# Expert blocks: turned rows through DRAM and VectorE transposes instead of TensorE transposes

### What is the reference?

```python
x = attention(q, k, v, s)                  # 4 x 8 heads, 576 tokens, 64 wide, with a learned decay bias
x = x as (2304 tokens, 512)
# experts: 8 experts, each token goes to its best two (top2, weights by softmax of the two)
for e in range(8):
    for k in range(2):
        mask = top2[:, k] == e
        h = np.maximum(x[mask] @ w1[e], 0.0)          # 512 -> 1024
        out[mask] += top2_w[mask, k, None] * (h @ w2[e])   # 1024 -> 512
# gated layer: 512 -> 1536 -> 512
out = (sigmoid(x @ w_gate) * (x @ w_val)) @ w_out
```

### What was edited?

- GpSimd gathers all blocks ahead into a ring of 8 row tiles, SyncE stores each tile sorted in DRAM (`sorted_d`), and ScalarE reads it back (4 DMAs a block) with its 32-column groups placed on the partition quadrants. VectorE turns all 32x32 squares of that tile in one transpose. The first two blocks are still turned by TensorE.
- The relu result is turned by 16 VectorE transposes a block, each moving 32 rows of 256 columns from one quadrant to another.
- The weights are loaded by quadrant, so that their rows match that order of the inner dimension.
- The second product runs two blocks behind the first, not one.
- Low halves of the rows are made by VectorE; the splitting of the weights of experts 1 to 7 and of the gate and value weights moves from VectorE to GpSimd, after or between its gathers.
- Expert loads: the w1 part waits for the first products of the expert that leaves the slot, the w2 part for its second products.

```diff
+RING = 8
+AHEAD = 10
+QUADS = P // 32
...
 # SyncE
-            sp.wait_ge(xs_loaded, 32)
-            load_expert(1, 1, parts)
+            for j in range(2, 6):
+                store_rows(j)
+            load_quads(1, parts[0], (0, 1))
+            store_rows(6)
+            store_rows(7)
+            load_quads(1, parts[0], (2, 3))
+            store_rows(8)
+            store_rows(9)
+            load_quads(1, parts[1], (0, 1))
+            load_quads(1, parts[1], (2, 3))
...
+            for j in range(AHEAD, BLOCKS):
+                store_rows(j)
...
             for e in range(2, E):
-                sp.wait_ge(y_made, n + 1)
-                sp.wait_ge(w_split, W_CHUNKS * (e - 1))
-                load_expert(e, e % 2, parts)
+                sp.wait_ge(h_made, n)
+                for quads in ((0, 1), (2, 3)):
+                    load_quads(e, parts[0], quads)
+                sp.wait_ge(y_made, n + 1)
+                for quads in ((0, 1), (2, 3)):
+                    load_quads(e, parts[1], quads)
...
 # GpSimd
-            with pool.Fori(1, BLOCKS - 2) as i_:
-                rows_low(i_ + 1)
-                gather(i_ + 2)
-                hidden_low(i_)
+            def split_expert(e):
+                slot = e % 2
+                for n in range(W_CHUNKS):
+                    cols = slice(W_CHUNK * n, W_CHUNK * (n + 1))
+                    source, high, low = raw[slot][:, cols], WX[:, slot, 0, cols], WX[:, slot, 1, cols]
+                    pool.wait_ge((w1_loaded if n < W1_CHUNKS else w2_loaded)[slot], 16 * QUADS * (e // 2 + 1))
+                    nc.gpsimd.tensor_copy(high, source).then_inc(w_high, 1)
+                    pool.wait_ge(w_high, 16 + W_CHUNKS * (e - 1) + n + 1)
+                    nc.gpsimd.tensor_tensor(low, source, high.bitcast(F32), ALU.subtract).then_inc(w_split, 1)
+
+            for j in range(RING):
+                gather(j)
+            told_sorted(2)
+            told_sorted(3)
+            for j in range(RING, AHEAD):
+                pool.wait_ge(xs_turned, j - RING + 1)
+                gather(j)
+            for j in range(4, RING):
+                told_sorted(j)
+            split_expert(1)
+            for j in range(AHEAD, BLOCKS):
+                if j >= 2 * RING:
+                    told_sorted(j - RING)
+                gather(j)
+            for j in range(BLOCKS - RING, BLOCKS):
+                told_sorted(j)
+            for e in range(2, E):
+                split_expert(e)
...
 # ScalarE
+            def load_x(i):
+                act.wait_ge(x_sorted, i - 1)
+                at_least(act, xq_turned, i - 2)
+                for q_ in range(QUADS):
+                    act.dma_start(xq[32 * q_:32 * q_ + 32, :].rearrange("p (a n) -> p a n", a=QUADS),
+                                  sorted_d.rearrange("(i a p) n -> i p a n", a=QUADS, p=32)
+                                  [i, :, :, P * q_:P * q_ + P]).then_inc(xq_loaded, 16)
...
+            def iteration(i):
+                hidden_high(i - 2)
+                if not (isinstance(i, int) and i == 2):
+                    block_out(i - 3)
+                if not (isinstance(i, int) and i + 2 >= BLOCKS):
+                    load_x(i + 2)
+                if not (isinstance(i, int) and i + 1 >= BLOCKS):
+                    block_in(i + 1)
+                hidden_out(i)
...
 # VectorE
+            def turn_h(i):
+                dve.wait_ge(h_copied, i + 1)
+                at_least(dve, hTl_done, PARTS * i)
+                for a_ in range(QUADS):
+                    for q_ in range(QUADS):
+                        last = nc.vector.transpose(
+                            hTraw[32 * q_:32 * q_ + 32, :].rearrange("p (c t) -> p c t", c=FC)[:, :, 32 * a_:32 * a_ + 32],
+                            hs[32 * a_:32 * a_ + 32, F // QUADS * q_:F // QUADS * (q_ + 1)]
+                            .rearrange("p (c k) -> p c k", c=FC))
+                    last.then_inc(h_turned, 1)
+
+            def iteration(i):
+                hidden_low(i - 2)
+                turn_h(i - 1)
+                if not (isinstance(i, int) and i + 1 >= BLOCKS):
+                    turn_rows_in(i + 1)
+                    rows_low(i + 1)
...
 # TensorE
-            with pe.Fori(1, BLOCKS - 1) as i_:
-                block_hidden(i_)
-                block_in(i_ + 1)
-                block_out(i_ - 1)
-                block_turned(i_)
+            block_hidden(0)
+            block_hidden(1, (hsTh, hsTl), PC)
+            block_hidden(2)
+            block_out(0)
+            with pe.Fori(3, BLOCKS) as i_:
+                block_hidden(i_)
+                block_out(i_ - 2)
```

More of the change, by code:

```diff
@@ L251, in program @@
         WGl = g("WGl", [P, DC, F2], F32R)
+        WVl_at = g.at
         WVl = g("WVl", [P, DC, F2], F32R)
+        low_b_at = g.at
         WOl_b = g("WOl_b", [P, WOB, DM], F32R)
[L254 to L266, removed]
+        ring_at = WVl_at
+        ring_ = Places(nc, ring_at)
+        ring = [ring_(f"ring{i}", [P, DM], F32) for i in range(RING)]
+        assert ring_.at <= low_b_at
+        m = Places(nc, low_b_at)
+        hsTh = m("hsTh", [P, F], F32R)
+        hsTl = m("hsTl", [P, F], F32R)
+        assert m.at <= g.at
+        m = Places(nc, g.at)
+        xq = m("xq", [P, DM], F32)
+        xTraw = m("xTraw", [P, DM], F32)
+        xsTh = m("xsTh", [P, DM], F32R)
+        xsTl = m("xsTl", [P, DM], F32R)
+        hs = m("hs", [P, F], F32)
+        hTraw = m("hTraw", [P, F], F32)
+        late_at = -(-(g.at + GT * DM * 4 + 2 * 4 * DC * GN) // 64) * 64
+        late = Places(nc, late_at)
+        ys = late("ys", [P, DM], F32)
+        gv = late("gv", [P, GN], F32)
+        assert m.at <= late_at and late.at <= end, (m.at, late.at, end)
         n_ = Places(nc, free_at)
@@ L308, in program @@
         x2l.append(y("x2l1", [P, DC, GN], F32R))
-        gv = Places(nc, g.at)("gv", [P, GN], F32)
-        assert max(y.at, g.at + 4 * GN) <= end, (y.at, g.at, end)
+        assert y.at <= late_at, (y.at, late_at)
         def turning(g, i):
@@ L344, in program @@
         tab_d = nc.dram_tensor("tab_d", [N, 4], F32).ap()
+        sorted_d = nc.dram_tensor("sorted_d", [BLOCKS * P, DM], F32).ap()
         dve_passed = sem("dve_passed")
@@ L417, in program @@
         w_split = sem("w_split")
-        idx_set = sem("idx_set")
-        xs_loaded = sem("xs_loaded")
+        gathered = [sem(f"gathered{i}") for i in range(RING)]
+        row_put = [sem(f"row_put{i}") for i in range(RING)]
+        x_sorted = sem("x_sorted")
+        xq_loaded = sem("xq_loaded")
+        xq_turned = sem("xq_turned")
         xs_turned = sem("xs_turned")
@@ L423, in program @@
         h_made = sem("h_made")
+        h_turned = sem("h_turned")
         h_copied = sem("h_copied")
-        h_turned = sem("h_turned")
         hT_copied = sem("hT_copied")
@@ L455, in program, with put_at, y_bank, x_chunks @@
         qd, kd, vd = (x.rearrange("b h s d -> (b h) s d") for x in (q, k, v))
+        w1q = w1.rearrange("e (q c a) f -> e q a c f", q=QUADS, c=DC)
+        w2q = w2.rearrange("e (q c a) n -> e q a c n", q=QUADS, c=FC)
         block = ctx.enter_context(nc.Block())
+        def put_at(j):
+            return row_put[j % RING], 16 * (j // RING + (j % RING >= 2))
+        def y_bank(i):
+            return PD[:, 512:1024] if isinstance(i, int) and i == BLOCKS - 1 else PD[:, 0:512]
+        def x_chunks(tile):
+            return tile[:, :].rearrange("p (a c i) -> p c a i", a=QUADS, c=DC)
+        def in_chunks(tile):
+            return tile[:, 0:DM].rearrange("p (c a i) -> p c a i", c=DC, a=QUADS)
         outs = (PD[:, 0:512], PD[:, 512:1024], PC[:, 512:1024])
@@ L557, in _, with load_quads, store_rows @@
             load_v(0, 0)
[L559 to L571, removed]
+            parts = ((w1q, 0, W1C, F, w1_loaded), (w2q, W1C, W1C + W2C, DM, w2_loaded))
+            def load_quads(e, part, quads):
+                dram, c0, c1, width, loaded = part
+                for q_ in quads:
+                    sp.dma_start(raw[e % 2][32 * q_:32 * q_ + 32, c0:c1].rearrange("p (c f) -> p c f", f=width),
+                                 dram[e, q_]).then_inc(loaded[e % 2], 16)
+                sp.wait_ge(loaded[e % 2], 16 * (QUADS * (e // 2) + quads[-1] + 1))
+            def store_rows(j):
+                sp.wait_ge(gathered[j % RING], 16 * (j // RING + 1))
+                sp.dma_start(sorted_d[P * j:P * j + P, :], ring[j % RING][:, :]).then_inc(row_put[j % RING], 16)
             def store_r(pr):
@@ L662, in _ @@
                             sp.wait_ge(ff_loaded, 16 * (DC * n + c_ + 1))
-            n = sp.value_load(blocks_upto[0:1, E - 2:E - 1], min_val=0, max_val=BLOCKS)
+            n = sp.value_load(blocks_upto[0:1, E - 2:E - 1], min_val=1, max_val=BLOCKS)
             sp.wait_ge(y_made, n + 1)
-            sp.wait_ge(w_split, W_CHUNKS * (E - 1))
             wo = f_out.rearrange("(c p) n -> p c n", p=P)
@@ L671, in _ @@
```

(219 more changed lines are left out.)

11 lines of the change are left out of this document (2 added, 9 removed).

### Where does the old version spend its time?

The page is one execution under the profiler, slowest core; times in us unless marked ns, Lnnn a source line. Parts: engine busy times, 40 slices in busy tenths (PEclk is TensorE's granted clock), DMA queues, the critical chain, the costliest instruction groups (busy, mean ns, idle before and its releaser), DMA issues.

```text
span 1262.3 us, 23613 instructions
## 1 busy us (share of the span) xinstructions
PE 1232.8 (98%) x7378; PEld 1070.6 (85%) x7379; DVE 487.1 (39%) x900; ACT 491.4 (39%) x1068; POOL 366.9 (29%) x415
## 2 busy tenths in 40 slices
PE   8899999989999999999999999999999999999998
PEld 7777777778888888888888888899999999999997
DVE  7788887643051414232322170522131322213111
ACT  6788888524343333334333333312122121221211
POOL 4224442234354444444444464210010100100000
PEclk9999999999999999999999999999999999999999
DMA  4743332552334662424251411311010100100000
GB/s 102 212 100 85 91 88 50 206 176 57 110 106 130 211 223 68 150 75 154 70 165 51 133 50 46 97 28 49 1 51 25 51 25 0 50 25 0 25 1 25
DMA packets 102953, 106.06 MB, mean 84 GB/s; under 512 B 70666, under 2 KB 70816, under 8 KB 102876
## 3 DMA queue, kind: packets, MB, share of 16 engines
q1 hardware_dynamic: 85372, 68.56, 18.3%
q0 software_dynamic: 7280, 20.86, 5.9%
q10 hardware_dynamic: 10256, 16.06, 3.6%
HBM read 84.47 MB, written 22.81 MB: 85 GB/s over the span
## 4 chain that ended last, share of the span: by engine, by line
PE 84%; DVE 7%; issue 4%; DMA 2%; SPq 1%; ACT 1%; DVEq 0%; ACTq 0%; POOL 0%; POOLq 0%
PE PB L1722 10%; PE PB L1721 10%; PE PB L1720 10%; PE PD L1720 9%; PE PD L1722 9%; PE PD L1721 9%; PE PA L1722 4%; PE PA L1720 4%; PE PA L1721 4%; PE PC L1755 3%; PE PC L1551 2%; DVE probT L1157 2%; PE PA L1728 1%; PE PC L1721 1%; DVE Q L1147 1%
## 5 line engine op out<-in xcount | busy, mean ns | idle before, releaser
L1385 DVE CAST WX<-raw 128x1024 fp32r<-128x1024 f32 x56 | 55.2, 986 | 275.7 <-DMA raw<-in_moe_w 275.7
L829 POOL TENSOR_TENSOR hsTl<-hsT,hsTh 128x512 fp32r<-128x512 f32 x84 | 123.5, 1491 | 113.4 <-ACT hsT L1055 113.4
L1428 DVE TENSOR_TENSOR gv<-sig,PB 128x384 f32<-128x384 f32 x72 | 39.9, 554 | 298.9 <-PE PB L1722 298.7
L1720 PE MATMUL PB<-WX,xsTh 128*128 x344 | 137.5, 400 | 2.0 <-POOL xsTl L820 1.5
L1720 PE MATMUL PD<-WX,hsTh 128*128 x336 | 135.2, 402 | 0.0
L1722 PE MATMUL PB<-WX,xsTl 128*128 x344 | 134.8, 392 | 0.0
L1721 PE MATMUL PB<-WX,xsTh 128*128 x344 | 134.5, 391 | 0.0
L1722 PE MATMUL PD<-WX,hsTl 128*128 x336 | 131.6, 392 | 0.0
L1721 PE MATMUL PD<-WX,hsTh 128*128 x336 | 130.9, 390 | 0.0
L1093 ACT ACTIVATE sig<-PA 128x384 f32<-128x384 f32 x72 | 35.4, 492 | 187.0 <-PE PA L1722 187.0
L900 ACT ACTIVATE prob<-scores,nmax 128x128 f32<-128x128 f32 (+4 forms) x160 | 95.7, 598 | 22.8 <-DVE nmax L1178 19.4
(11 more groups left out here) (266 smaller groups left out, 2637.4 us busy)
## 6 DMA issues: line engine op xcount, KB each, us to landing
raw<-in_moe_w SPq DMA_DIRECT2D x28, 1024.0 KB, 5.6
y_d<-ys ACTq DMA_DIRECT2D x43, 256.0 KB, 3.2
out<-fin SPq DMA_DIRECT2D x18, 256.0 KB, 2.2
RT<-r_d SPq DMA_DIRECT2D x30, 144.0 KB, 2.9
qin<-in_q SPq DMA_DIRECT2D x32, 128.0 KB, 2.4
vin<-in_v SPq DMA_DIRECT2D x32, 128.0 KB, 2.3
raw<-in_moe_w ACTq DMA_DIRECT2D x4, 1024.0 KB, 11.3
x_d<-xtok SPq DMA_DIRECT2D x8, 512.0 KB, 3.3
```

The costliest lines, as they stand in the source:

```text
L829: nc.gpsimd.tensor_tensor(hsTl[:, cols], hsT[:, cols], hsTh[:, cols].bitcast(F32), ALU.subtract).then_inc(hTl_done, 1)
L1385: nc.vector.tensor_copy(high, source).then_inc(w_high, 1)
L1428: nc.vector.tensor_tensor(gv[:, :], sig[:, :], PB[:, 512 * (f % 2):512 * (f % 2) + GN], ALU.mult).then_inc(gv_done, 1)
L1720: pe.matmul(acc, hi, w_hi, start=first, stop=False)
```

### What were the times without the change?

| | before |
|---|---|
| median of 3 runs | 1266.21 us (1263.87 to 1267.15) |
| span of the profiled execution | 1262.3 us |
| PE busy | 1232.8 us, 98% of the span |
| PEld busy | 1070.6 us, 85% |
| DVE busy | 487.1 us, 39% |
| ACT busy | 491.4 us, 39% |
| POOL busy | 366.9 us, 29% |
| chain that ended last, share by engine | PE 84%, DVE 7%, issue 4%, DMA 2% |

### Did it help?

Change in run time: +10.1%.

The kernel became slower: 1394.12 us (median of 4 runs, 1389.70 to 1396.14) after 1266.17 us, a ratio of 1.101 with a 95% interval of 1.099 to 1.103.

A forecast was written before the change was run, and what follows sets the result against it. It took TensorE to go on bounding the expert blocks, at 11.0 us a block on average with VectorE's loop hardly under it. Sum: 1266 - 53 (blocks) + 4 (start) + 27 (expert 2 stall) = 1244 us; predicted 1243, range 1210 to 1280 us.

The forecast's parts named there:

- TensorE bounds the blocks before, and loses 1.6 us of transposes a block: Expert blocks: TensorE is busy without a gap at 12.3 us a block; removing its transposes saves about 65 us over 41 blocks.
- The loop on VectorE and ScalarE comes to 10.5 us, a block to 11.0 us: Hidden-row halves, 16 transposes, row transpose, copy and relu fit hardly under TensorE's 10.7 us; 53 us of gain are left.
- The rest of the loop, 4.9 us in the forecast: The loop without its 16 transposes of 5.6 us: high and low halves of hidden rows, row transpose, its copy, relu.
- VectorE's subtract takes 0.69 us: Expert blocks: time of one VectorE subtract of 128x512, taken from the profile of the kernel before.
- Expert 2 comes late, 12 to 42 us, about 27: GpSimd's splitting and gathers, then SyncE's stores, delay expert 2 to 112 to 142 us; TensorE wants it after some 100 us.
- The way to the slower side, transposes of 0.45 us and a loop of 12.1 us: Slower case: VectorE's loop leaves 8 us of gain; with a 20 us stall and the start, 1282 us; chance of slower 0.20.
- About 4 us for a longer start, nothing behind the expert blocks: Outside the expert blocks: the start grows by about 4 us, and the sum has no term for the part behind them.

### Why was the prediction wrong?

It forecast 1243 us (1210 to 1280) where the kernel before took 1266 us; the changed kernel took 1394 us. The main cause: the blocks are no longer paced by TensorE but by a loop through VectorE and ScalarE, which takes 13.5 us where nothing disturbs it and 14.87 us on the mean. Before a block took 12.3 us, and TensorE's two products need 10.7. Of these 13.5 us, 7.24 are the sixteen transposes on VectorE that turn the hidden rows: with a single transpose in their place the blocks went at 11.0 us and the kernel took 1273 us.

- **TensorE bounds the blocks before, and loses 1.6 us of transposes a block.** Right. The blocks stood at 12.3 us in a row, and with the single transpose they came down to 11.0 us.
- **The loop on VectorE and ScalarE comes to 10.5 us, a block to 11.0 us.** This step failed. The loop takes 13.5 us undisturbed, so 41 blocks cost 49 us more than before, where 53 us less were forecast. It went wrong in two terms. A transpose of 32x256 was taken at 0.35 us, half of a subtract of twice the columns; it takes 0.436 us, and one starts every 0.45 us: 7.24 and not 5.6 us. Left out altogether were the four DMA issues by which ScalarE asks for later rows. They stand in its program between VectorE's row transpose and the relu, and cost 1.8 to 1.9 us a block. With only these issues moved ahead of ScalarE's wait for VectorE, the quiet block took 11.4 to 11.7 us and the kernel 1345 us, 49 us less. The rest of the loop, 4.9 us in the forecast, took about 4.4 us.
- **VectorE's subtract takes 0.69 us.** Only while GpSimd is idle. The change moves the weight splitting to GpSimd, and the prediction looked at GpSimd's time alone; the subtracts of hidden rows took 1.22 us on the mean, and a pair, 1.29 us alone, up to 5.8 us beside it. With experts 2 to 7 hardly loaded and split, nearly all their blocks took 13.5 us, and the kernel 1360 us, 34 us less.
- **Expert 2 comes late, 12 to 42 us, about 27.** The mechanism is right: the first weights of this expert were ready 143 us after the first product (112 to 142 were forecast). TensorE waited 9.6 us in the changed kernel, since slow blocks want the expert later, and 38.4 us with the blocks made fast by the single transpose. There the blocks gained what was forecast: without that wait, 41 of them took 53 us less than before. The kernel still came out 8 us slower than before, by a wait 11 us longer than forecast and by time outside the blocks.
- **The way to the slower side, transposes of 0.45 us and a loop of 12.1 us.** It named the right engine and even the right size of a transpose, but came to 1282 us, because that loop lacks the issues and the stretched subtracts.
- **About 4 us for a longer start, nothing behind the expert blocks.** 7.0 us arose before and 6.3 us behind them. In the first 25 us the granted clock was 0.93, in the next 25 us 0.87, where it had been 1.00, and between 1125 and 1175 us it was 0.93. The change hardly touches either stage. What lowered the clock there stays open, and so does how much of the 13 us it cost.

The sum for the expert blocks, measured: 41 distances between blocks, 1.2 us more each for the quiet loop, 49 us; longer blocks 56 us, of which 44.6 us are stretched pairs of subtracts. In the stretch from block 9 to block 33 the leaving out of the loads and splits took back 39 us; the rest lies beside expert 1's splitting and that of the gate and value weights. No run leaves those out, but the trace shows the same cause there: beside the gate and value weights three pairs took 5.33, 5.81 and 4.11 us, 11.4 us more than three times 1.29, and their three blocks were 12.9 us over 13.5 us each. About 9 us more lie in the first blocks and in the second products that now follow the last relu.

### What carries over to other kernels?

Work taken off the engine that bounds must fit into the time that is left as a loop and not as a sum for each engine: go once round all waits, in the program order of every engine, and count its DMA issues, too. Here sixteen transposes of 32x256 took 7.24 us, and one of 128x1024, the same number of elements, 1.25 us: take the time of one from a row of its own size, or expect a fixed part. And when work moves to an engine that is idle, ask which instructions of its neighbour it slows down, and what stands behind it in its order.

### What did the runs show of the hardware?

- A VectorE transpose of float32 took 436 ns for 256 columns, 711 ns for 512 and 1245 ns for 1024. From the last two, an estimate: a column costs 1.04 ns and an instruction about 0.18 us beside it, and sixteen have some 2.8 us of that fixed part. The Trainium skill, page "Vector Engine (DVE) Microarchitecture Reference", section 3.8, says that a transpose keeps up one element per cycle and lane. The rows fit that with a cycle of 1.04 ns, a length that no run here shows by itself; the surprise was the fixed part.
- Four DMA issues of 64 KB each mostly took ScalarE 1.8 to 2.0 us, 0.33 us each (median) and some 0.15 us between them.
- A pair of VectorE subtracts of 128x512 with both inputs in SBUF took 1.29 us alone, 3.61 us beside GpSimd's splitting of expert weights (copies and subtracts of 128x1024) and 5.81 us beside that of gate and value weights (128x1536), while sixteen transposes beside the splitting of expert weights kept their 7.24 us.
